# Slot weights of a mixture of experts: products moved to GpSimd, their sums moved up on TensorE, and the order of VectorE's routing work changed

## What was changed

On VectorE the five operations that make the weights' high and low parts move ahead of the wait for the prefix sums. The two products that make `weight_hot` move from VectorE to GpSimd. TensorE's 36 sums into the slots' weights move from behind `turn_x(1, 1)` to right behind the table's sums, ahead of `turn_x(0, 0)`. VectorE's plan of experts (which tile belongs to which expert) moves ahead of its copy of the table, and the low parts of the first matrix go behind that copy. ScalarE takes the exponential for the weights ahead of its fourth high part instead of behind it.

```diff
@@ gpsimd, behind the memset of prev
+            pool.wait_ge(weight_parts, 1)
+            pool.wait_ge(tile_known, 1)
+            for c, part in enumerate((weight_hi, weight_lo)):
+                nc.gpsimd.tensor_tensor(weight_hot[:, :, c * WIDE:(c + 1) * WIDE], tile_hot[:, :, :],
+                                        part[:, :, :].rearrange("p c t -> p (c t)").unsqueeze(2).to_broadcast([P, 2 * T, WIDE]),
+                                        ALU.mult).then_inc(weights_hot, 1)
             pool.wait_ge(slots_ready, 1)
@@ scalar
-            for w in range(2):
-                for half in range(2):
-                    hi_weights(0, 0, w, half)
+            for w, half in ((0, 0), (0, 1), (1, 0)):
+                hi_weights(0, 0, w, half)
 
             act.wait_ge(gap_ready, 1)
             nc.scalar.activation(gap[:, :], gap[:, :], ACT.Exp).then_inc(gap_exp, 1)
+            hi_weights(0, 0, 1, 1)
             hi_x(0)
@@ vector, behind the scan that gives member_ready
+            dve.wait_ge(gap_exp, 1)
+            link(nc.vector.tensor_scalar(weight[:, 1, :], gap[:, :], 1.0, 1e-9, ALU.add, ALU.add))
+            link(nc.vector.reciprocal(weight[:, 0, :], weight[:, 1, :]))
+            link(nc.vector.tensor_tensor(weight[:, 1, :], gap[:, :], weight[:, 0, :], ALU.mult))
+            link(nc.vector.tensor_copy(weight_hi[:, :, :], weight[:, :, :]))
+            nc.vector.tensor_tensor(weight_lo[:, :, :], weight[:, :, :], weight_hi[:, :, :], ALU.subtract).then_inc(weight_parts, 1)
+
             dve.wait_ge(prefix_done, 1)
...
-            dve.wait_ge(gap_exp, 1)
-            link(nc.vector.tensor_scalar(weight[:, 1, :], gap[:, :], 1.0, 1e-9, ALU.add, ALU.add))
-
-            lo_weights(0, 0, 0, 0)
-            link(nc.vector.reciprocal(weight[:, 0, :], weight[:, 1, :]))
...
-            dve.wait_ge(table_done, 1)
-            nc.vector.tensor_scalar(table[:, :], ps_p[:, 0, 0:MAXT], -1.0, float(N), ALU.mult, ALU.add).then_inc(slots_ready, 1)
-
             link(nc.vector.tensor_scalar(first_tile[:, :], start[:, :], 1.0 / P, None, ALU.mult))
...
             nc.vector.tensor_copy(opens[:, :], etab_f[:, :]).then_inc(plan_ready, 1)
-            lo_weights(0, 0, 0, 1)
+
+            dve.wait_ge(table_done, 1)
+            nc.vector.tensor_scalar(table[:, :], ps_p[:, 0, 0:MAXT], -1.0, float(N), ALU.mult, ALU.add).then_inc(slots_ready, 1)
+            for half in range(2):
+                lo_weights(0, 0, 0, half)
...
             lo_x(0)
-
-            for c, part in enumerate((weight_hi, weight_lo)):
-                link(nc.vector.tensor_tensor(weight_hot[:, :, c * WIDE:(c + 1) * WIDE], tile_hot[:, :, :],
-                                             part[:, :, :].rearrange("p c t -> p (c t)").unsqueeze(2).to_broadcast([P, 2 * T, WIDE]),
-                                             ALU.mult))
-            nc.vector.memset(picked[:, 0, 0, 0:1], 0.0).then_inc(weights_hot, 1)
 
             for half in range(2):
                 lo_weights(0, 0, 1, half)
@@ tensor, behind the table's sums
             mm.then_inc(table_done, 1)
 
+            pe.wait_ge(weights_hot, 2)
+            for n in range(2 * T):
+                mm = nc.tensor.matmul(ps_p[:, 1, 0:2 * WIDE], lane_hot[:, n, :], weight_hot[:, n, :], start=(n == 0), stop=(n == 2 * T - 1))
+            mm.then_inc(weights_done, 1)
...
             turn_x(0, 0)
             hidden_of(0, 0)
             turn_x(1, 1)
-
-            pe.wait_ge(weights_hot, 1)
-            for n in range(2 * T):
-                mm = nc.tensor.matmul(ps_p[:, 1, 0:2 * WIDE], lane_hot[:, n, :], weight_hot[:, n, :], start=(n == 0), stop=(n == 2 * T - 1))
-            mm.then_inc(weights_done, 1)
 
             pe.wait_ge(plan_ready, 1)
```

More of the change, by code:

```diff
@@ L265, in sparse_attention_moe_kernel @@
         plan_ready = sem("plan_ready")
+        weight_parts = sem("weight_parts")
+        tile_known = sem("tile_known")
         weights_hot = sem("weights_hot")
@@ L901, in _ @@
             nc.vector.tensor_tensor(at_lane[:, :], slot_f[:, :], at_tile[:, :], ALU.subtract)
-            link(nc.vector.tensor_tensor(tile_hot[:, :, :], iota_t[:, :].unsqueeze(1).to_broadcast([P, 2 * T, WIDE]),
-                                         at_tile[:, :].unsqueeze(2).to_broadcast([P, 2 * T, WIDE]), ALU.is_equal))
+            nc.vector.tensor_tensor(tile_hot[:, :, :], iota_t[:, :].unsqueeze(1).to_broadcast([P, 2 * T, WIDE]),
+                                    at_tile[:, :].unsqueeze(2).to_broadcast([P, 2 * T, WIDE]), ALU.is_equal).then_inc(tile_known, 1)
+            dve.wait_ge(tile_known, 1)
             for c in range(2):
@@ L921, in lo_weights @@
                     sub.then_inc(lo_ready[w], 1)
-            dve.wait_ge(gap_exp, 1)
-            link(nc.vector.tensor_scalar(weight[:, 1, :], gap[:, :], 1.0, 1e-9, ALU.add, ALU.add))
-            lo_weights(0, 0, 0, 0)
-            link(nc.vector.reciprocal(weight[:, 0, :], weight[:, 1, :]))
-            link(nc.vector.tensor_tensor(weight[:, 1, :], gap[:, :], weight[:, 0, :], ALU.mult))
-            link(nc.vector.tensor_copy(weight_hi[:, :, :], weight[:, :, :]))
-            link(nc.vector.tensor_tensor(weight_lo[:, :, :], weight[:, :, :], weight_hi[:, :, :], ALU.subtract))
-            dve.wait_ge(table_done, 1)
-            nc.vector.tensor_scalar(table[:, :], ps_p[:, 0, 0:MAXT], -1.0, float(N), ALU.mult, ALU.add).then_inc(slots_ready, 1)
             link(nc.vector.tensor_scalar(first_tile[:, :], start[:, :], 1.0 / P, None, ALU.mult))
```

## What the kernel has to compute

```python
scores = np.where(scores >= kth, scores, -1e9)       # 4 batches, 8 heads, 576 tokens, 64 features
x = (softmax(scores) @ v).transpose(...)             # 2304 tokens x 512
noisy_logits = x @ w_gate + log1p(exp(x @ w_noise)) * noise
top2 = the two best experts; top2_w = softmax of their two logits
for e in range(8):
    for k in range(2):
        mask = top2[:, k] == e
        h = np.maximum(x[mask] @ w1[e], 0.0)         # 512 -> 1024
        out[mask] += top2_w[mask, k, None] * (h @ w2[e])   # 1024 -> 512
```

## Baseline

| what | value |
|---|---|
| median of 3 runs | 1274.41 us (1274.08 to 1274.81) |
| the profiled execution's own time, and its span | 1274.3 us, 1272.6 us |
| PE, DVE, ACT, POOL busy over the span | 85%, 67%, 54%, 42% |
| POOL, sum of two 128x288 arrays (L454), mean | 798 ns |
| first, second product of the one-hots for the weights (DVE, L957) | 1.85 us from 717.53, 1.81 us from 719.41 |
| first `hidden_of` on PE (L1185) | 717.67 to 724.83 us |
| first `turn_h` on PE (L1196) | from 729.04 us |

### Its profile

One profiled execution on the slowest core, in us unless ns is written; L12 is line 12 of the kernel. 1 busy time (PEld: TensorE's weight loads), 2 busy tenths in 40 slices (PEclk: granted clock), 3 DMA queues, 4 the chain that ended last, 5 costly groups with the idle time before them and its releaser, 6 DMA issues.

```text
span 1272.6 us, 22963 instructions
## 1 busy us (share of the span) xinstructions
PE 1084.5 (85%) x6629; PEld 911.0 (72%) x6630; DVE 858.8 (67%) x2640; ACT 681.1 (54%) x1391; POOL 535.9 (42%) x608
## 2 busy tenths in 40 slices
PE   5877777788877788777875799999999999999997
PEld 3666666677766676666764678787878787888886
DVE  6999999999999999999996842424242424242121
ACT  4777777777877777777776142424242424242221
POOL 5545455545545454545540213434343424352221
PEclk9899999999889998999997699999999999999999
DMA  6602201221022202220100452525252525221110
GB/s 196 220 10 57 56 27 32 57 57 40 19 56 57 57 5 54 56 57 26 32 20 10 145 187 73 180 70 177 70 177 68 175 68 175 69 61 60 59 60 1
DMA packets 78062, 97.79 MB, mean 77 GB/s; under 512 B 47839, under 2 KB 47839, under 8 KB 77986
## 3 DMA queue, kind: packets, MB, share of 16 engines
q1 hardware_dynamic: 67346, 66.12, 17.1%
q0 software_dynamic: 10320, 30.16, 7.3%
q10 hardware_dynamic: 320, 0.59, 0.2%
HBM read 79.80 MB, written 20.71 MB: 79 GB/s over the span
## 4 chain that ended last, share of the span: by engine, by line
DVE 50%; PE 28%; DMA 12%; issue 6%; POOL 2%; ACT 1%; DVEq 1%; POOLq 0%; ACTq 0%; SPq 0%
DVE work L774 14%; PE ps_o L1211 13%; DVE top L788 12%; PE ps_h L1185 10%; DMA out<-y_sb,out_rows 5%; DVE fold L783 5%; DVE low L792 4%; DVE low L780 4%; DVE fold L761 4%; DVE top L766 4%; DMA prev<-out,out_rows 4%; DMA xin<-x_dram,tile_rows 2%; PE ps_s L1196 2%; DVE pick L797 1%; PE ps_x L1168 1%
## 5 line engine op out<-in xcount | busy, mean ns | idle before, releaser
L1119 PE MATMUL ps_o<-vA,pT 128*128 128x128 f32 (+3 forms) x1600 | 228.2, 301 | 132.6 <-ACT pT L641 129.8
L1119 PEld LDWEIGHTS ps_o<-vA,pT 128*128 128x128 f32 (+3 forms) x1600 | 199.7, 195 | 162.1 <-ACT pT L641 161.9
L1211 PE MATMUL ps_o<-W,hh 128*128 x688 | 224.0, 397 | 4.7 <-DVE hl L972 4.7
L1185 PE MATMUL ps_h<-W,xh 128*128 (+1 forms) x688 | 224.6, 397 | 2.4 <-DVE xl L951 2.4
L461 POOL TENSOR_TENSOR fold<-fold 128x288 int32<-128x288 int32 x144 | 121.9, 865 | 164.8 <-DVE fold L761 164.8
L987 DVE SCALAR_TENSOR_TENSOR y_sb<-ps_o,slot_weight,prev 128x512 f32<-128x512 f32 x43 | 32.3, 751 | 226.4 <-DMA prev<-out,out_rows 114.5
L454 POOL TENSOR_TENSOR fold<-scores 128x288 int32<-128x288 int32 x144 | 114.9, 798 | 158.8 <-ACT scores L594 158.8
L788 DVE MAX8 top<-work 128x8 f32<-128x288 f32 x432 | 174.5, 445 | 0.0
L608 ACT ACTIVATE drop<-scores,kth 128x576 bf16<-128x576 f32 x142 | 109.3, 770 | 95.4 <-DVE kth L801 94.9
L727 ACT ACTIVATE hh<-ps_s 128x512 fp32r<-128x512 f32 x86 | 46.8, 596 | 203.7 <-PE ps_s L1196 199.8
L1093 PE MATMUL ps_p<-ident,expd 128*128 128x128 f32 (+1 forms) x720 | 151.8, 297 | 3.3 <-ACT drop L608 3.3
(11 more groups left out here) (159 smaller groups left out, 1865.6 us busy)
## 6 DMA issues: line engine op xcount, KB each, us to landing
raw<-w SPq DMA_DIRECT2D x16, 2048.0 KB, 9.6
q_raw<-q_t SPq DMA_DIRECT2D x64, 144.0 KB, 2.9
k_raw<-k_t SPq DMA_DIRECT2D x60, 144.0 KB, 2.9
out<-zeros SPq DMA_DIRECT2D x18, 256.0 KB
vA<-v SPq DMA_DIRECT2D x32, 128.0 KB, 2.6
x_dram<-o_fin SPq DMA_DIRECT2D x32, 128.0 KB, 2.1
prev<-out,out_rows POOLq DMA_INDIRECT x43, 3.4
out<-y_sb,out_rows POOLq DMA_INDIRECT x43, 2.8
```

The lines of the kernel that those rows point to most:

```text
L1119: mm = nc.tensor.matmul(ps_o[a:z, 0:P], pT[0:rows, s % 2, c * P + a:c * P + z], vA[u][0:rows, h, c, :], start=(c == 0), stop=(c == KB))
L1185: mm = nc.tensor.matmul(ps_h[:, b, :], x[:, c, :], w, start=(c == 0 and k == 0), stop=(c == DC - 1 and k == 2))
L1211: mm = nc.tensor.matmul(ps_y[:, :], x[:, f, :], w, start=(f == 0 and k == 0), stop=(f == FC - 1 and k == 2))
```

## Forecast, written ahead of the run

The bound was taken to be a chain from the first tile's rows to the load of expert 1's second matrix: transpose 4.6 us late against 3.7 us saved, TensorE about even, sum +1 us, so 1275.2 us, range 1271.6 to 1278.0.

## Measured

Change in run time: +0.34%.

The kernel with the change takes 1278.5 us (median of 8 runs, 1277.18 to 1280.49) against 1274.52 us for the kernel before in the same runs: a ratio of 1.0034, with a 95% interval of 1.0025 to 1.0043. It is slower by about 4.3 us by the ratio, by 4.0 us between the medians. The profiled execution took 1278.8 us, its span is 1277.1 us (before: 1272.6 us).

The account below looks back on a forecast made before the run.

Parts of the forecast that it names:

- The step that failed: The two weight products on GpSimd run from near 700.5 to near 709 us, ahead of the table's sums, so stay hidden.
- The products on GpSimd: The two products for the weights, scaled from 798 ns for 288 elements, take about 4.4 us each on GpSimd.
- The five small operations and their wait for the exponential: On VectorE ahead of the table: the operations on the weights wait for the exponential and delay the table some 0.7 us.
- The products off VectorE's chain: Taking the two products out of the chain to the load of expert 1's second matrix saves some 3.7 us.
- The weights' sums at half clock: Ahead of the first transpose, the 36 sums take about 8.3 us at clock 0.50; the transpose ends 4.6 us late.
- TensorE's own path: TensorE gets 4.2 us back behind the first hidden layer, so its path comes out about even.
- The load itself: The load of expert 1's second matrix was put at 9.67 us, starting about 1 us later.
- The rival that the forecast named: Wider sums raise the clock, the load starts 1.7 us earlier: about 1272.5 us; no chance of its own given.

## Afterwards

### Why the prediction was wrong

The forecast was 1275.2 us, up to 1278.0, and no change beyond 0.2% as the likeliest; the kernel takes 1278.5 us, 0.34% more.

The step that failed: "on GpSimd, ... they start near 700.5 us and end near 709, ahead of the table's sums, so they stay hidden". GpSimd's own time did stay hidden: each product took 3.58 us, and both were over before the table's sums had begun. What was missed is that they hold VectorE, which makes the one-hots at that moment. VectorE's second half of `row_hot` took 3.63 us instead of 0.98, the first quarter of `lane_hot` 3.89 instead of 1.35 us; each ended about its own usual duration behind the end of a product. Those 5.2 us lie on the path of the table, and the first rows, the transpose and the load follow from the table. **This is the main cause**: with the products left out, and everything else of the change kept, the kernel took 1274.33 us, 0.9999 of before; with the products alone added to the kernel before, it took 1281.07 us, 1.0044 of before, with the same two instructions held and the table 5.18 us late (a fall of the granted clock behind the weights' sums may have a part in that time). With the sums put back behind the second transpose, too, leaving the products out brought the time from 1281.02 to 1277.09 us. With memsets added there instead, which read no array, neither was held.

The Trainium skill, "SBUF — State Buffer", section "Who interferes with whom", states this rule: a VectorE instruction with two inputs in SBUF (the on-chip memory) contends with a GpSimd instruction that reads SBUF, not with one that only writes it. It calls the ports that the two share an exclusive lock, and says that the order of issue decides who blocks. The traces agree: beside the products the held half took 3.63 us, and each of the two held instructions began behind the start of a product; beside the memsets both halves together took 1.88 us, as before.

The profile before the change had a sign of it, too. In attention VectorE takes a pairwise maximum of two halves, with two inputs, while GpSimd makes its sums. The longest duration of that maximum stands far above its median, while that of VectorE's search for the largest, with one input, does not. Only two of the 144 are long (1082 and 1048 ns), and they are the two that began while a GpSimd sum was running; the others took 0.40 to 0.45 us, also where a GpSimd sum began behind them. One line's view of the kernel before (shortest, median, longest in ns):

```profile
L761 DVE TENSOR_TENSOR fold<-scores x144: 400/449/1082, 8.8 to 665.3; 128x288 f32<-128x288 f32 x144
...
L788 DVE MAX8 top<-work x432: 435/444/457, 12.4 to 672.4; 128x8 f32<-128x288 f32 x144
```

The other terms of the sum (starts are counted from the start of the logarithm on ScalarE, right behind attention):

- The products on GpSimd, forecast 4.4 us each, took 3.58 us each: the estimate was too large, without effect on the sum.
- The five small operations and their wait for the exponential ahead of the table, forecast 0.7 us, cost 0.6 us in the run without the products: right.
- The products off VectorE's chain, forecast 3.7 us, gave 3.7 us from the first transpose to the load of the second matrix: right.
- The weights' sums at half clock: the mechanism was right (granted clock 0.50), the term was a little too large. With the 0.7 us of the wait in it, the first transpose was to be 4.6 us late, so 3.9 us for the sums; in the run without the products they delay it by 3.1 us (it starts 15.4 us behind the table's sums, before 12.3). They held TensorE for 7.7 us from their start to the transpose's, not for 8.3. What the forecast put at nothing is that the rows came later too: in that run the first gather took 5.34 us to land, before 3.75, so that about half of the 3.1 us would have been there without the sums.
- These three come to 0.6 + 3.1 - 3.7 = 0.0 us, which is what the run without the products measured (its load starts at 38.48 us, before at 38.49). Forecast for the same was +1 us.
- TensorE's own path, forecast about even: in the run without the products the first `turn_h` starts at 41.66 us, before at 41.75: right.
- The load itself took 10.87 us and not 9.67 in the profiled execution, 1.2 us that the forecast did not have. Its cause is open: it was issued closer behind the load of the first matrix, but at the same distance it took 9.40 us in the run without the products.

The rival that the forecast named, a clock that the wider sums raise, did not come: it stayed at 0.50 through all of them, and rose only during the first hidden layer. Moving them, on the other hand, is not what made the kernel slow: with the sums alone put back behind the second transpose it took 1281.02 us, 1.0037 of before. There they take 4.2 to 4.4 us and stand in front of `turn_h` again. In the traces of both kernels with all 36 sums put back, with and without the products on GpSimd, the chain that ended last runs through them in place of the load, and the clock fell to 0.50 behind them for some 3 us. It fell so in the kernel before with the products added, too. Cut to 2, the sums left it at 1.00; in the trace before, all 36 had left it there too, so this is not what happens every time.

### What to carry to other kernels

Before work is moved from VectorE to GpSimd, look at what VectorE does in those microseconds: where both read arrays from on-chip memory, and VectorE two of them, one stands still until the other's instruction is over, so a product that nobody waits for can still cost time: here two of 3.58 us held VectorE for 5.2 us. A sign in the profile is a two-input group on VectorE whose longest duration is far above its median while one-input groups beside it keep theirs. A stretch of short matrix products may cost more than its own time: see in the windows what the granted clock is before, in and behind it. And do not add up the gains of two edits before asking whether the chain that ends last stays the same: putting the sums back started the load earlier and gained nothing, as TensorE's path then ended last.

### What the runs showed of the hardware that was not expected

GpSimd's gathers seem to be held by VectorE in the same way, the other way round. With the low parts of the first matrix (2.28 us each, two arrays read) put right behind the table's copy, the first gather's instruction, which takes its row numbers from on-chip memory, took 2.91 us; before, beside short operations, it took 1.35 us. The timeline of the kernel after, on GpSimd and VectorE:

```profile
715.13 4.48 DVE L934 TENSOR_TENSOR W<-raw,W 128x2048 fp32r<-128x2048 f32 x2
715.52 2.91 POOL L559 DMA_INDIRECT xin<-x_dram,table  x1 [9.69 <-DVE table L950]
```

That GpSimd waits here for the first low part is read from the times (715.13 + 2.28 = 717.4 us, then about 1 us of its own) and was not tried by itself. The trace of the kernel before has a case like it: a GpSimd copy of one column of the table, begun at 714.05 us beside a low part that ended at 716.14 us, took 2.13 us, up to 716.18 us; the same copy took 0.20 us in the kernel after, with no low part beside it. In the kernel after the late gather is covered by the weights' sums; with the sums put back the first rows landed 5.2 to 5.3 us behind the gather's start, against 3.75 us before.

In the kernel after, TensorE was busy without a gap for 15.6 us, from 707.1 to 722.7 us, with the sums for the table and for the weights, and its granted clock stayed at 0.50 (1.2 GHz) throughout; it rose to 1.00 only during the first hidden layer, between 729 and 730 us; that layer had begun at 725.0 us.
